# Squares in float32 on column halves, and keys by values on 96 rows of tokens

### What is the reference?

```python
B, H, S, D = 8, 8, 576, 64                      # q, k, v: float32
kv = np.einsum('bhsd,bhse->bhde', k, v)
out = np.einsum('bhsd,bhde->bhse', q, kv)
rms = np.sqrt(np.mean(out * out, axis=-1, keepdims=True) + 1e-06)
x = out / rms * g_norm                          # then [B * S, H * D] = [4608, 512]
x = (1 / (1 + exp(-(x @ w_gate))) * (x @ w_val)) @ w_out     # hidden 1536
h = x @ w_in                                    # hidden 2048
result = np.where(h > 0, h, exp(np.minimum(h, 0)) - 1) @ w_out2
```

### Which lines change?

- Squares: the 256-column part is squared by VectorE in float32 into one tile with the 320-column part, which ScalarE squares as before. The high and low parts and GpSimd's square are gone. Two float32 matmuls of 288 tokens each, with 64-column weights, put their sums on the lower and the upper half of PSUM's rows; factors are handled as two halves of 288 tokens.
- In a step the squares matmuls now stand ahead of the queries.
- Keys and values are loaded as 96 rows of 6 tokens, the two heads beside each other, in place of 128 rows of 9 tokens with 64 rows for each head. The 12 matmuls of a pair contract over 96 rows; each head writes its own column half.
- The ring holds 4 pairs in place of 5, and the first weight chunk is loaded after the first four pairs.
- GpSimd prepares the first weights without a square in between; VectorE's weight splits are at other steps.

```diff
+    HALF_S = S // 2
     RING = 10
-    QR = 5
+    QR = 4
+    KT = 6
+    KR = S // KT
...
-                 ("qkv", [P, QR, 3, RT, D], F32, 12 * KIB),
-                 ("sq", [P, 2, ODD], F32, 69 * KIB + 3840),
-                 ("sq_even", [P, EVEN], F32, 69 * KIB + 6400),
-                 ("sq_hi", [P, 2, EVEN], F32R, 69 * KIB + 7424),
-                 ("sq_lo", [P, 2, EVEN], F32R, 69 * KIB + 9472),
-                 ("sum_w", [P, H, P + 2], F32R, 69 * KIB + 14080),
+                 ("q_in", [P, QR, RT, D], F32, 12 * KIB),
+                 ("kv_in", [P, QR, 2, 2, KT, D], F32, 22 * KIB),
+                 ("sq", [P, 2, S], F32, 69 * KIB + 3840),
+                 ("sum_w", [P, NP, D + 2], F32, 69 * KIB + 14080),
...
+        def half(c):
+            return slice(c * HALF_S, (c + 1) * HALF_S)
+
+        def array_half(c):
+            return slice(c * D, (c + 1) * D)
+
...
-                    sp.dma_start(qkv[:, p % QR, n].rearrange("r t d -> r (t d)"),
-                                 a[p // NP, 2 * hp:2 * hp + 2].rearrange("h (r t) d -> (h r) (t d)", t=RT)).then_inc(
-                                     s_qkv[n][p % QR], 16)
+                    heads = a[p // NP, 2 * hp:2 * hp + 2]
+                    if n == 0:
+                        sp.dma_start(q_in[:, p % QR].rearrange("r t d -> r (t d)"),
+                                     heads.rearrange("h (r t) d -> (h r) (t d)", t=RT)).then_inc(s_qkv[n][p % QR], 16)
+                    else:
+                        sp.dma_start(kv_in[0:KR, p % QR, n - 1].rearrange("r h t d -> r h (t d)"),
+                                     heads.rearrange("h (r t) d -> r h (t d)", t=KT)).then_inc(s_qkv[n][p % QR], 16)
...
-                if p == 3:
-                    load_chunk(0)
...
+            load_chunk(0)
...
-                    pool.wait_ge(s_cast, 2)
+                    pool.wait_ge(s_cast, 1)
                 pool.tensor_copy(weight_split(c, i, 0), weight_item(c, i)).then_inc(s_whi, 1)
 
-            EARLY = dict(zip((2, 3, 5, 6, 7, 9, 10, 11, 13, 14, 15, 17, 18, 19), EARLY_ITEMS))
-            SUM_PART = {2: (0, 0), 3: (0, 1), 4: (0, 2), 8: (0, 3), 10: (1, 0), 11: (1, 1), 12: (1, 2), 16: (1, 3)}
-            for n in range(PAIRS):
-                pool.wait_ge(s_o_sb, 2 * n + 1)
-                wait_count(pool, s_lowsq, n)
-                src = o[:, n % RING, strips_of(0)]
-                pool.tensor_tensor(sq_even[:, :], src, src, ALU.mult).then_inc(s_even, 1)
-                if n in SUM_PART:
-                    c, part = SUM_PART[n]
-                    weight_sums(c, (part,))
-                if n in EARLY:
-                    high(*EARLY[n])
+            for c in range(2):
+                weight_sums(c, (0,))
+                high(c, P1)
+                weight_sums(c, (1,))
+                high(c, P2)
+                weight_sums(c, (2,))
+                high(c, P6)
+                high(c, P5)
+                high(c, P7)
+                high(c, P3)
+                weight_sums(c, (3,))
+                high(c, P4)
...
-                                          qkv[:, slot, 0, t:t + 2, :].rearrange("r t d -> r (t d)"), ident[:, :])
+                                          q_in[:, slot, t:t + 2, :].rearrange("r t d -> r (t d)"), ident[:, :])
...
-                    for t in range(RT):
+                    for t in range(KT):
                         for h in range(2):
-                            rows = slice(h * D, (h + 1) * D)
-                            mm = pe.matmul(KV[h], qkv[rows, slot, 1, t, :], qkv[rows, slot, 2, t, :],
-                                           start=(t == 0), stop=(t == RT - 1))
+                            mm = pe.matmul(KV[h], kv_in[0:KR, slot, 0, h, t, :], kv_in[0:KR, slot, 1, h, t, :],
+                                           start=(t == 0), stop=(t == KT - 1))
...
-                        wait_count(pe, s_sq, 2 * n + c - 1)
+                        if c == 0:
+                            wait_count(pe, s_o_sb, 2 * n - 1)
+                        else:
+                            wait_count(pe, s_sq, n)
...
-                        pe.wait_ge(s_cast, 1)
+                        pe.wait_ge(s_const, SUM_READY)
                     if m == 0:
                         wait_count(pe, s_rms, n // NP)
-                    pe.wait_ge(s_sq, 2 * n + 2)
-                    weights = sum_w[:, :, :].rearrange("p n c -> p (n c)")
-                    w0, w1 = (weights[:, factor_rows(n, c) * P:(factor_rows(n, c) + 1) * P] for c in range(2))
-                    pe.matmul(MS[:, 0:ODD], w1.bitcast(F32), sq[:, n % 2, :], start=(m == 0), stop=False)
-                    pe.matmul(MS[:, 0:EVEN], w0, sq_hi[:, n % 2, :], start=False, stop=False)
-                    pe.wait_ge(s_lowsq, n + 1)
-                    pe.matmul(MS[:, 0:EVEN], w0, sq_lo[:, n % 2, :], start=False, stop=(m == NP - 1)).then_inc(s_ms, 1)
+                    pe.wait_ge(s_even, n + 1)
+                    pe.wait_ge(s_sq, n + 1)
+                    heads = sum_w[:, :, :].rearrange("p n c -> p (n c)")[:, m * D:(m + 1) * D]
+                    for c in range(2):
+                        mm = pe.matmul(MS[array_half(c), 0:HALF_S], heads, sq[:, n % 2, half(c)], start=(m == 0),
+                                       stop=(m == NP - 1))
+                    mm.then_inc(s_ms, 1)
...
-                        pe.wait_ge(s_cast, 2)
+                        pe.wait_ge(s_cast, 1)
...
-                        pe.matmul(RB[c][:, 0:WIDTH[c]], w, r_both[:, b2, 0:WIDTH[c]], start=True,
-                                  stop=True).then_inc(s_rb, 1)
+                        pe.matmul(RB[c][:, 0:HALF_S], w, r_both[:, b2, :], start=True, stop=True).then_inc(s_rb, 1)
...
+                squares(p)
                 queries(p)
-                squares(p)
...
-                        wait_count(act, s_ms, n - 1)
-                        act.activation((sq_hi, sq)[c][:, n % 2, :], O[c][:, 0:WIDTH[c]], ACT.Square).then_inc(
-                            s_sq, 1)
+                    wait_count(act, s_ms, n - 1)
+                    act.activation(sq[:, n % 2, EVEN:S], O[1][:, 0:ODD], ACT.Square).then_inc(s_sq, 1)
...
-                    act.activation(rms[0:D, :], MS[0:D, 0:ODD], ACT.Sqrt, bias=eps_col[0:D, 0:1]).then_inc(s_rms, 1)
+                    act.activation(rms[:, :], MS[:, 0:HALF_S], ACT.Sqrt, bias=eps_col[:, 0:1]).then_inc(s_rms, 1)
...
-                rows = slice(LOW_ROWS, LOW_ROWS + 2 * H)
-                dve.tensor_tensor(r_both[rows, b % 2, :], rinv[rows, :], r_both[rows, b % 2, :].bitcast(F32),
-                                  ALU.subtract).then_inc(s_rlo, 1)
+                for c in range(2):
+                    rows = slice(D * c + LOW_ROWS, D * c + D)
+                    low = dve.tensor_tensor(r_both[rows, b % 2, :], rinv[rows, :], r_both[rows, b % 2, :].bitcast(F32),
+                                            ALU.subtract)
+                low.then_inc(s_rlo, 1)
...
-                    dve.scalar_tensor_tensor(out=x_place(n)[:, strips_of(c)], in0=o[:, n % RING, strips_of(c)],
-                                             scalar=g_col[:, 0:1], in1=RB[c][:, 0:WIDTH[c]],
+                    dve.scalar_tensor_tensor(out=x_place(n)[:, half(c)], in0=o[:, n % RING, half(c)],
+                                             scalar=g_col[:, 0:1], in1=RB[c][:, 0:HALF_S],
                                              op0=ALU.mult, op1=ALU.mult).then_inc(s_x, 1)
 
-            def low_squares(n):
-                dve.wait_ge(s_even, n + 1)
-                dve.wait_ge(s_sq, 2 * n + 1)
+            def even_squares(n):
+                dve.wait_ge(s_o_sb, 2 * n + 1)
                 wait_count(dve, s_ms, n - 1)
-                dve.tensor_tensor(sq_lo[:, n % 2, :], sq_even[:, :], sq_hi[:, n % 2, :].bitcast(F32),
-                                  ALU.subtract).then_inc(s_lowsq, 1)
+                src = o[:, n % RING, strips_of(0)]
+                dve.tensor_tensor(sq[:, n % 2, strips_of(0)], src, src, ALU.mult).then_inc(s_even, 1)
...
-                    low_squares(p - LO)
+                    even_squares(p - LO)
...
-            EARLY = dict(zip((4, 5, 7, 8, 9, 11, 12, 13, 15, 16, 17, 19, 20, 21), EARLY_ITEMS))
+            EARLY = dict(zip((6, 7, 8, 9, 10, 11, 12, 14, 15, 16, 17, 18, 19, 20), EARLY_ITEMS))
...
```

More of the change, by code:

```diff
@@ L146, in build @@
         with ExitStack() as stack:
-            (qkv, rinv, sq, sq_even, sq_hi, sq_lo, sum_w, spread_w, o, qt, raw_w, tmp_w, r_both, kv, rms, sum_f,
-             spread_f) = view(stack, [
-                 ("qkv", [P, QR, 3, RT, D], F32, 12 * KIB),
-                 ("rinv", [P, ODD], F32, 69 * KIB),
-                 ("sq", [P, 2, ODD], F32, 69 * KIB + 3840),
-                 ("sq_even", [P, EVEN], F32, 69 * KIB + 6400),
-                 ("sq_hi", [P, 2, EVEN], F32R, 69 * KIB + 7424),
-                 ("sq_lo", [P, 2, EVEN], F32R, 69 * KIB + 9472),
-                 ("sum_w", [P, H, P + 2], F32R, 69 * KIB + 14080),
```

(36 more changed lines are left out.)

### Where does the old version spend its time?

One profiled execution on the slowest core, in us unless ns is written; L12 is line 12 of the kernel. 1 busy time (PEld: TensorE's weight loads), 2 busy tenths in 40 slices (PEclk: granted clock), 3 DMA queues, 4 the chain that ended last, 5 costly groups with the idle time before them and its releaser, 6 DMA issues.

```text
span 1632.0 us, 26562 instructions
## 1 busy us (share of the span) xinstructions
PE 1611.2 (99%) x10328; PEld 1533.0 (94%) x10328; DVE 1216.3 (75%) x1477; ACT 831.7 (51%) x1301; POOL 132.9 (8%) x130
## 2 busy tenths in 40 slices
PE   7999999999999999999999999999999899999998
PEld 5779999999999999999999999999999788888887
DVE  4988888885688654777777676776776788888885
ACT  6785556554565443444443554554555444444443
POOL 4421222210222000000000000000000000000000
PEclk9999999999999999999999999999999999999999
DMA  8984888879687458553333754433459644444442
GB/s 289 336 304 169 298 306 307 303 271 335 219 302 278 167 177 297 197 222 139 133 126 130 279 230 148 153 118 134 145 178 387 217 131 130 129 130 133 135 141 67
DMA packets 189756, 338.21 MB, mean 207 GB/s; under 512 B 14528, under 2 KB 132800, under 8 KB 189632
## 3 DMA queue, kind: packets, MB, share of 16 engines
q1 hardware_dynamic: 183520, 319.74, 56.0%
q10 hardware_dynamic: 6112, 16.78, 2.8%
HBM read 190.71 MB, written 145.75 MB: 206 GB/s over the span
## 4 chain that ended last, share of the span: by engine, by line
PE 93%; DMA 3%; DVE 2%; ACT 1%; issue 1%; SPq 0%; ACTq 0%; DVEq 0%
PE pair L941 51%; PE pair L974 16%; PE pair L1005 13%; PE pair L1007 6%; PE pair L853 2%; PE pair L883 1%; PE pair L868 1%; PE pair L843 1%; DMA raw<-u_elu 1%; PE pair L898 1%; DMA u_elu<-e 1%; DMA u_elu<-s1b 0%; DMA out_dram<-s 0%; DMA qkv<-in_v_dram 0%; DMA qkv<-in_q_dram 0%
## 5 line engine op out<-in xcount | busy, mean ns | idle before, releaser
L941 PE MATMUL pair<-ring,wreg 128*128 128x384 f32 x5040 | 876.1, 334 | 1.6 <-ACT s1b L1303 0.9
L941 PEld LDWEIGHTS pair<-ring,wreg 128*128 128x128 f32 x5040 | 873.4, 188 | 3.2 <-ACT s1b L1303 1.2
L1005 PE MATMUL pair<-wreg,ring 128*128 128x512 f32 x1008 | 353.5, 396 | 5.7 <-ACT s L1368 2.0
L1562 DVE TENSOR_TENSOR s<-s,pair 128x768 f32<-128x768 f32 (+1 forms) x216 | 190.8, 884 | 135.0 <-PE pair L941 101.2
L1007 PE MATMUL pair<-wreg,ring 128*128 128x256 f32 x1008 | 281.0, 279 | 0.0
L974 PE MATMUL pair<-ring,wreg 128*128 128x384 f32 x1512 | 262.2, 334 | 0.0
L974 PEld LDWEIGHTS pair<-ring,wreg 128*128 128x128 f32 x1512 | 262.1, 188 | 0.0
L1005 PEld LDWEIGHTS pair<-wreg,ring 128*128 128x128 f32 x1008 | 189.2, 188 | 52.7 <-ACT s L1349 2.4
L1484 DVE TENSOR_TENSOR ring<-raw,ring 128x1024 fp32r<-128x1024 f32 (+1 forms) x162 | 180.5, 1133 | 67.6 <-ACT ring L1145 52.4
L1007 PEld LDWEIGHTS pair<-wreg,ring 128*128 128x128 f32 x1008 | 189.8, 188 | 0.0
L1174 ACT ACTIVATE s<-s 128x384 f32<-128x384 f32 x108 | 56.9, 527 | 180.3 <-DVE s L1562 180.3
(11 more groups left out here) (116 smaller groups left out, 1487.9 us busy)
## 6 DMA issues: line engine op xcount, KB each, us to landing
wreg<-weight_items SPq DMA_DIRECT2D x70, 512.0 KB, 6.4
raw<-u_elu SPq DMA_DIRECT2D x34, 1024.0 KB, 7.6
u_gated<-ub SPq DMA_DIRECT2D x144, 192.0 KB, 3.2
weight_items<-out_w SPq DMA_DIRECT2D x50, 512.0 KB, 4.6
weight_items<-out_x SPq DMA_DIRECT2D x48, 512.0 KB, 4.6
x_raw<-x_attention SPq DMA_DIRECT2D x44, 384.0 KB, 5.2
wreg<-weight_items ACTq DMA_DIRECT2D x28, 512.0 KB, 8.1
raw_k<-u_gated SPq DMA_DIRECT2D x6, 2304.0 KB, 8.4
```

The lines of the kernel that those rows point to most:

```text
L941: mm = pe.matmul(dst[:, g, 0:NT], w[:, a, cols], ring[:, slot, b, kt, :], start=(i in STARTS and kt == a == b == 0), stop=(kt == 1 and a = ...
L1005: pe.matmul(dst[:, 0, :], s[:, 0, 2 * c + kt, :], w[:, :, cols], start=(i in STARTS and c == kt == 0), stop=False, skip_group_check=True)
L1562: dve.tensor_tensor(acc, acc, pp, ALU.add).then_inc(s_comb, 1)
```

### How long did it take before?

| | before |
|---|---|
| time, median of 3 runs | 1636.55 us (1634.31 to 1637.74) |
| the profiled execution, its own time | 1633.84 us |
| span of that execution in the trace | 1632.0 us |
| TensorE (PE) busy | 1611.2 us (99%) |
| VectorE (DVE) busy | 1216.3 us (75%) |
| ScalarE (ACT) busy | 831.7 us (51%) |
| GpSimd (POOL) busy | 132.9 us (8%) |
| mean DMA rate | 207 GB/s |

### Faster or slower?

The kernel now needs 0.96% more time.

| | before | after |
|---|---|---|
| time, median of 4 runs | 1636.15 us (1634.31 to 1637.74) | 1650.97 us (1646.73 to 1657.62) |
| ratio to before | | 1.0096, 95% interval 1.0076 to 1.0116 |
| span in the trace | 1632.0 us | 1644.9 us |
| 20 to 120 us: TensorE busy | 99.73 us | 81.03 us |
| 20 to 120 us: VectorE busy | 87.04 us | 67.92 us |

The kernel is slower by 14.8 us. The trace after is that of the fastest of its four runs (1646.73 us), so its span is only 12.9 us longer. TensorE, VectorE and ScalarE (79.20 us of the 100 before, 60.63 after) are less busy in the attention stage, the DMA engines are full, and they move less. (The DMA share adds up the time of the packets over the 16 engines; it can pass 1.)

What follows compares the result with a forecast made beforehand. TensorE was taken to pace the attention stage, with VectorE and DMA holding back most of its gain. Steps (6 to 9 us) and start (about 2 us, some paid back) summed to 8.5 us: 1628 us, range 1620 to 1637.

Steps and rivals of the forecast that it cites:

- The step that failed: Attention-stage loads: a pair's loads and store, 1.18 MB, take 3.1 us at 375 GB/s; fewer bytes aren't moved.
- The way to a slower kernel: Attention-stage loads: keys and values in 1,536-byte runs on 96 partitions move at some 300 GB/s; 1640 us; chance of slower 0.09.
- TensorE's gain: A TensorE step in the attention stage falls by 0.7 us to about 2.8, worth 22 us over 32 steps.
- the 105 that I gave for all pairs: Attention stage before the change: all 32 pairs take about 105 us, at 3.51 us for one step.
- the 0.54 us: Queries in an attention-stage step: four matmuls, two on each row half, take 0.54 us, shown as evidence of overlap.
- VectorE would eat most of TensorE's gain: Attention stage: VectorE takes 3.2 to 3.3 us a step, so 0.2 to 0.3 come through, 6 to 9 us.
- The start: Start of the kernel: first weights loaded behind the fourth pair shorten the 6.74 us wait for its queries, about 2 us.

### Why was the prediction wrong?

I forecast 1628 us, faster; the kernel takes 1650.97 us against 1636.15, slower by 14.8 us (ratio 1.0096).

**The main cause: loading keys and values to 96 of 128 partitions lowers the DMA rate, and the attention stage then waits for its loads.** The rate from 20 to 120 us fell from 322 to 288 GB/s, while the DMA engines' busy share rose from 0.90 to 1.08: they are full and move less. Put alone into the kernel before (with the ring of four), the 96-row keys and values made it 1649.63 us; undone alone in the changed kernel, the time was 1636.12 us. With the keys' loads left out after the first four pairs and all else as changed, it was 1633.55. In a kernel of loads and nothing else, 128 partitions took 393 GB/s with runs of 2,304 bytes and 369 with 1,536; partitions 0 to 95 took 261 and 273. So it is the number of partitions, and not the run length.

**The step that failed** was that a pair's loads and store, 1.18 MB, would still take 3.1 us, at the 375 GB/s of before. I counted the bytes, found them unchanged, and let the rate stand, although the trace before had the DMA engines busy all of the 20 us from 80 to 100 and the change alters the shape of two thirds of the loads. At 288 GB/s a pair takes 4.1 us, and that is the pace of the stage: its steps went from 3.55 to 4.07 us, 13.9 us over 27 steps. The rest is small: the fifth pair's keys by values start 0.9 us later, and the end of the stage adds 0.8 (the second group of the first feed-forward product starts at 150.94 us in place of 135.32, 15.6 us later in all). Of these 15.6 us 2.7 come back after the stage, which leaves the 12.9 in the span.

**The way to a slower kernel was named, but with too low a price and two culprits.** I had the 96-partition loads at some 300 GB/s, 3.6 us a pair and 1640 us, and put it down to shorter runs and fewer partitions together. 1.18 MB at 300 GB/s take 3.9 us; 3.6 comes out only if queries and stores still move at 375. A pair took 4.07. Runs cut to 6 and 3 tokens on 128 partitions cost 5.4 us; that kernel has twice as many DMAs for keys and values as well, and it still ran at 312 GB/s.

The Trainium skill, page "SBUF — State Buffer", section "Door 1: The DMA port swizzle", says that the DMA rate depends on which partitions a transfer reaches, and that partitions 0 to 63 reach only half of the memory's ports; it has 196 GB/s for them at 1 MiB. The loads alone agree: 204 GB/s on 64 partitions. An estimate from that page for 96 (two thirds of the bytes through half of the ports, at 218 GB/s) is 327 GB/s. The loads alone took 273 there, and 281 with every second pair on partitions 32 to 127. So the direction agrees, and what sets 273 stays open.

**TensorE's gain was sized too high.** I had a step falling from 3.51 to 2.8 us; undisturbed steps took 3.04. Keys by values went to 0.85 (0.8 forecast), the squares from 0.97 to 0.49 (0.65 forecast). But the queries went from 0.54 to 0.70 and the spread from 0.26 to 0.46. With keys and values back on 128 rows, the squares' gain of 0.33 was given back in full by these two, and the step was 3.54; there, with the queries ahead of the squares again, the queries were back at 0.54 and the spread stayed at 0.47. I had priced the parts one by one and held their neighbours fixed. (32 steps of 3.51 us also come to 112 us, not the 105 that I gave for all pairs; the forecast didn't use that figure.)

I had also read the 0.54 us as the whole time of the queries. In the chain it stands for five of their eight instructions; the timeline before has the other three start at 82.77 to 82.88 us, while keys by values run to 83.04. Where all eight stand behind another group, they take 0.70. With the 96-row keys and values in the kernel before, where the queries come straight after them, it was 0.70 as well. So in the change itself the old order would hardly have brought the 0.16 us back; that combination was not run.

**That VectorE would eat most of TensorE's gain held.** With the keys' loads left out after four pairs the changed kernel took 1633.55 us, 0.2% under the kernel before, where a step of 3.04 us in place of 3.51 throughout would have given some 15 us over 32 steps. There each batch's reciprocal of 1.96 us on VectorE, with what follows it, stands in the chain of waits, and eight steps from 82.44 to 108.39 us took 3.24 each; I had VectorE at 3.2 to 3.3. Its square took 436 ns (430 forecast).

**The start.** I had forecast 2 us from loading the first weights behind the fourth pair. In the change the fourth pair's keys by values did begin 2 us earlier (17.66 us, 19.66 before), but a wait of the fifth pair came, behind the weight chunk. With keys and values on 128 rows the fifth pair's keys by values began at 22.29 us, 2.3 earlier than before; with 96 rows they began at 25.47, 0.9 later.

### What carries over to other kernels?

Where a view shows the DMA engines full, a change to the shape of a load is a change to the bottleneck: price it by its own rate, partitions first, even if the bytes are the same. Filling TensorE's rows better (96 in place of 64) is worth little where DMA sets the pace and the tile that feeds them uses fewer of the 128 partitions. And when products on different parts of the array change places, price the whole step: what one group gains can show up in the next.

### What did the runs show that I had not expected?

- In loads with runs of 1,536 bytes and nothing else running, a packet took 89 ns on average to 96 partitions and 67 ns to 128, with the DMA engines full in both.
- Moving every second pair to partitions 32 to 127 left the rate nearly where it was (281 against 273 GB/s).
- After some waits for a load, TensorE worked at a lower clock for a step. In the changed kernel it stood idle for 1.56 us before 51.01 us (queries) and for 0.91 before 52.91 (values). The keys by values then took 1.55 us and those of the next step 0.85; the squares beside them took 0.96 and 0.49. The granted clock was 0.54 from 50.90 to 57.50 us, so almost all at the lower of the two levels, 1.2 and 2.4 GHz, and 1.00 from 58.40 to 64.50. The steps at 25.47 and 86.24 us show the same; those after the single waits of 0.8 to 1.1 us from 102 to 123 us don't (0.92 us for keys by values). What this cost isn't shown: the DMA engines, which set the pace, were full meanwhile (share 1.08).
